# The second MLP's output product as seven block products, in a phase of its own per chunk

**Profile.** One profiled execution on the slowest core, in us unless ns is written; L12 is line 12 of the kernel. 1 busy time (PEld: TensorE's weight loads), 2 busy tenths in 40 slices (PEclk: granted clock), 3 DMA queues, 4 the chain that ended last, 5 costly groups with the idle time before them and its releaser, 6 DMA issues.

```text
span 968.3 us, 17365 instructions
## 1 busy us (share of the span) xinstructions
PE 945.9 (98%) x6016; PEld 841.7 (87%) x6016; DVE 588.6 (61%) x1193; ACT 421.2 (44%) x945; POOL 311.8 (32%) x366
## 2 busy tenths in 40 slices
PE   7889999999999999999999999999999999999998
PEld 5678888888888899999999999899888999999997
DVE  6678877766877675665768444446644456543344
ACT  4445546545644553544544433335322234433232
POOL 5948864221422175476574131112100002000000
PEclk9999999999999999999999999999999999999999
DMA  9522111111122134345346665555575555575631
GB/s 311 204 97 95 58 53 54 54 54 54 53 63 68 44 132 149 131 178 195 129 156 227 239 186 153 152 159 160 150 217 148 149 162 161 154 231 160 163 98 66
DMA packets 66172, 132.36 MB, mean 137 GB/s; under 512 B 7088, under 2 KB 7216, under 8 KB 66096
## 3 DMA queue, kind: packets, MB, share of 16 engines
q1 hardware_dynamic: 66096, 131.33, 43.1%
HBM read 104.56 MB, written 26.74 MB: 136 GB/s over the span
## 4 chain that ended last, share of the span: by engine, by line
PE 89%; DVE 3%; POOL 3%; ACT 2%; issue 1%; DMA 0%; POOLq 0%; DVEq 0%; SPq 0%; ACTq 0%
PE ps L1269 28%; PE ps L1271 27%; PE ps L1270 27%; POOL W L519 2%; PE ps L1188 1%; PE ps L1205 1%; PE ps L1343 1%; PE ps L1246 1%; PE ps L1222 1%; PE ps L1238 1%; PE ps L1225 1%; ACT L626 1%; DVE xs L967 0%; POOL vg_more L493 0%; ACT probd L626 0%
## 5 line engine op out<-in xcount | busy, mean ns | idle before, releaser
L1269 PE MATMUL ps<-xo,wu 128*128 128x384 f32 x504 | 168.6, 334 | 1.5 <-DVE gate_a L1093 1.5
L1270 PE MATMUL ps<-xo,wu 128*128 128x384 f32 x504 | 169.8, 337 | 0.0
L1271 PE MATMUL ps<-xo,wu 128*128 128x384 f32 x504 | 169.3, 336 | 0.0
L1269 PE MATMUL ps<-xs,W 128*128 128x384 f32 x384 | 133.6, 348 | 1.3 <-DVE xs L967 1.3
L1271 PE MATMUL ps<-xs,W 128*128 128x384 f32 x384 | 129.7, 338 | 0.0
L1270 PE MATMUL ps<-xs,W 128*128 128x384 f32 x384 | 129.2, 336 | 0.0
L1269 PE MATMUL ps<-W,ring 128*128 128x512 f32 x288 | 116.3, 404 | 0.0
L1271 PE MATMUL ps<-W,ring 128*128 128x512 f32 x288 | 113.4, 394 | 0.0
L1270 PE MATMUL ps<-W,ring 128*128 128x512 f32 x288 | 113.1, 393 | 0.0
L1269 PEld LDWEIGHTS ps<-xo,wu 128*128 128x128 f32 x504 | 94.6, 188 | 8.3 <-DVE gate_a L1093 1.8
L1270 PEld LDWEIGHTS ps<-xo,wu 128*128 128x128 f32 x504 | 94.5, 188 | 6.7
(11 more groups left out here) (132 smaller groups left out, 1712.6 us busy)
## 6 DMA issues: line engine op xcount, KB each, us to landing
wu<-wsplit SPq DMA_DIRECT2D x252, 256.0 KB, 2.9
wsplit<-wp SPq DMA_DIRECT2D x84, 256.0 KB, 2.0
W_raw<-w SPq DMA_DIRECT2D x8, 1024.0 KB, 13.9
qk<-qk SPq DMA_DIRECT2D x14, 576.0 KB, 4.0
gv<-wgv SPq DMA_DIRECT2D x12, 512.0 KB, 3.6
vw<-vwin SPq DMA_DIRECT2D x14, 384.0 KB, 3.1
out<-XY SPq DMA_DIRECT2D x18, 256.0 KB, 3.6
vg<-vgrp SPq DMA_DIRECT2D x26, 144.0 KB
```

The costliest lines, as they stand in the source:

```text
L1269: t_.matmul(dst, a_lo, b_hi, start=first, stop=False, skip_group_check=True)
L1270: t_.matmul(dst, a_hi, b_lo, start=False, stop=False, skip_group_check=True)
L1271: return t_.matmul(dst, a_hi, b_hi, start=False, stop=last, skip_group_check=True)
```

**Timings so far.**

| | before |
|---|---|
| median of 3 executions | 970.52 us |
| the profiled execution, its own time | 970.04 us |
| its span | 968.3 us |
| PE busy (instructions) | 945.9 us, 98% (6016) |
| DVE busy | 588.6 us, 61% (1193) |
| ACT busy | 421.2 us, 44% (945) |
| POOL busy | 311.8 us, 32% (366) |
| chain that ended last, share of PE | 89% |
| DMA queue 1 | 131.33 MB, 43.1% of 16 engines |
| wu<-wsplit | 252 loads of 256 KB, 2.9 us each to landing |
| wsplit<-wp | 84 stores of 256 KB, 2.0 us each to landing |

**Computes.**

```python
def _moe2_ref(x, w_gate, w_val, w_out, rms_g):      # x 2304 x 512, d_ff 1536
    rms = np.sqrt(np.mean(x * x, axis=-1, keepdims=True) + 1e-06)
    xn = x / rms * rms_g
    g = xn @ w_gate
    silu = g * (1.0 / (1.0 + np.exp(-g)))
    val = xn @ w_val
    return (silu * val @ w_out).astype(np.float32)
```

**Modification.** The output product takes the seven-product form as well: hidden features in pairs of tiles (even, odd) against the two halves of the 512 output columns and of the 768 tokens. The gated values of a chunk stay unsplit in `aa` (2 halves x 12 tiles). After the chunk's twelve tiles comes a phase of 7 x 6 products (`down2`), each two column blocks of three matmuls with 384 moving columns: the weight sums are stationary, so the output comes transposed, and the host turns it back. GpSimd makes the sums of the hidden values, ScalarE and VectorE split each operand into one of six buffers (`opd`), and seven products are put together in PSUM with three snapshots and four additions. `wo` and its splitting are gone; 42 more weight sums are made beside the first MLP (three a step instead of two, six buffers instead of three, three of seven low parts on VectorE), and stored and streamed like the others, 378 loads in all instead of 252. In the twelve tiles the products of two tiles are interleaved, on two pairs of banks, with no filler between them. The next chunk's input operands are split during the output phase.

```diff
-NWP = NP * F2
+HALF2 = F2 // 2
+NF = F2 + HALF2
+NWP = NP * NF
+NDN = NP * HALF2
+NITEM = NP * F2 + NDN
+OPD = 6
+NWPB = 6
+DVE_LOW = (0, 4, 5)
...
+    wpx = [[at(f"wpx{c}{i}", [P, 2, 256], F32R, xy_at + (c * 3 + i) * 2048) for i in range(3)] for c in range(ACH, NCH)]
-    wo = at("wo", [P, F2, 2, 512], F32R, slots_at + 20 * 4096)
-    ring2 = at("ring2", [P, 2, 2, 2, CH], F32R, xs_at + 5 * CH * 4)
+    aa = at("aa", [P, 2, F2, CH], F32, slots_at + 20 * 4096)
+    oa, ob, va, vb2 = (at(name, [P, 2, CH], F32, slots_at + 29 * 4096 + i * 2 * CH * 4) for i, name in enumerate(("out_a", "out_b", "low_a", "low_b")))
+    opd = at("opd", [P, OPD, 2, CH], F32R, xs_at + 5 * CH * 4)
+    gb_more = at("gate_b_more", [P, CH], F32, slots_at + 29 * 4096 + 3 * 2 * CH * 4)
+    gbs = (gb, gb_more)
...
-    CA, CB = ps[:, 1, 0:CH], ps[:, 2, 0:CH]
-    Y2 = [ps[:, i, :] for i in (3, 7, 0, 4, 5, 6)]
+    CA, CB = ([ps[:, b, 0:CH] for b in banks] for banks in ((1, 0), (2, 3)))
+    DA, DB, DC = ps[:, 4:6, 0:CH], ps[:, 6:8, 0:CH], ps[:, 1:3, 0:CH]
     def turn_bank(c, t):
-        return ps[:, 2, :] if c else ps[:, (3, 7)[t % 2], :]
+        return ps[:, 7, :] if c else ps[:, (3, 7)[t % 2], :]
...
+    def a_quarter(half, odd, q):
+        return aa[:, half, 2 * q + odd, :]
+    XO_AFTER = {8: 0, 12: 1, 16: 2, 20: 3, 24: 4, 28: 5, 32: 6}
...
+        def sum0(c, q):
+            hold(pool, opdlo_ready, NDN * c + q + 1)
+            hold(pool, b_done, F2 * c + 2 * q + 1)
+            g.tensor_tensor(a_quarter(0, 0, q), a_quarter(1, 0, q), a_quarter(0, 0, q), ALU.subtract).then_inc(sum0_ready, 1)
+            hold(pool, sum0_ready, HALF2 * c + q + 1)
+        def sum1(c, q):
+            d = 2 * HALF2 + q
+            hold(pool, prod_done, down_at(c, d - OPD) + 1)
+            hold(pool, b_done, F2 * c + 2 * q + 2)
+            g.tensor_tensor(opd_raw[:, d % OPD, 1, :], a_quarter(1, 1, q), a_quarter(0, 0, q), ALU.subtract).then_inc(sum1_ready, 1)
+        def sum4(c, q):
+            g.tensor_tensor(a_quarter(1, 0, q), a_quarter(1, 1, q), a_quarter(1, 0, q), ALU.subtract).then_inc(sum4_ready, 1)
+        def sum2(c, q):
+            hold(pool, opdlo_ready, NDN * c + HALF2 + q + 1)
+            g.tensor_tensor(a_quarter(0, 1, q), a_quarter(0, 1, q), a_quarter(1, 1, q), ALU.subtract).then_inc(sum2_ready, 1)
+            hold(pool, sum2_ready, 2 * (HALF2 * c + q) + 1)
+            g.tensor_tensor(a_quarter(0, 1, q), a_quarter(0, 1, q), a_quarter(0, 0, q), ALU.add).then_inc(sum2_ready, 1)
+        for f in range(NF):
             for p in range(NP):
                 if p < 4:
                     gate_sum(f, p)
-                weight_low(f, p)
-            if f == 5:
+                if PREP[p] not in DVE_LOW:
+                    weight_low(f, p)
+            if f == 7:
                 scale_y(ACH)
-            elif f == 9:
+            elif f == 14:
...
+        scale_y(LASTC)
+        for c in range(SC):
+            for q in range(HALF2):
+                sum0(c, q)
+            for q in range(HALF2):
+                sum1(c, q)
+            if c < SC - 1:
+                operand_low(c + 1, 1)
+            for q in range(HALF2):
+                sum4(c, q)
+            if c < SC - 1:
+                operand_low(c + 1, 3)
+            for q in range(HALF2):
+                sum2(c, q)
+            if c < SC - 1:
+                operand_low(c + 1, 5)
...
+        def inner_high(c, d):
+            o, q = divmod(d, HALF2)
+            if d >= OPD:
+                act.wait_ge(prod_done, down_at(c, d - OPD) + 1)
+            elif c:
+                act.wait_ge(prod_done, down_at(c - 1, NDN - OPD + d) + 1)
+            done = HALF2 * c + q + 1
+            if o == 0:
+                act.wait_ge(a_done, F2 * c + 2 * q + 1)
+                src = a_quarter(0, 0, q)
+            elif o == 1:
+                act.wait_ge(a_done, F2 * c + 2 * q + 2)
+                src = a_quarter(0, 1, q)
+            elif o == 2:
+                act.wait_ge(sum1_ready, done)
+                src = opd_raw[:, d % OPD, 1, :]
+            elif o == 3:
+                act.wait_ge(sum0_ready, done)
+                src = a_quarter(0, 0, q)
+            elif o == 4:
+                act.wait_ge(sum4_ready, done)
+                src = a_quarter(1, 0, q)
+            elif o == 5:
+                act.wait_ge(sum2_ready, 2 * done)
+                src = a_quarter(0, 1, q)
+            else:
+                src = a_quarter(1, 1, q)
+            a.activation(opd[:, d % OPD, 0, :], src, ACT.Copy).then_inc(opdhi_ready, 1)
+        def down_snapshot(c, k):
+            act.wait_ge(prod_done, down_at(c, 2 * HALF2 * k + HALF2 - 1) + 1)
+            if c:
+                act.wait_ge((c11_stored, c12_stored, c21_stored)[k], 16 * c)
+            a.activation((oa, ob, va)[k][:, :, :], DA, ACT.Copy).then_inc(dsnap_ready, 1)
+        for c in range(SC):
+            snapshot(F2 * c, 0)
+            if c == 0:
                 operand_high(0, 6)
-            if i == 1:
-                squares(LASTC)
-            if final:
-                operand_high(c + 1, 0)
...
+        def inner_low(c, d):
+            o, q = divmod(d, HALF2)
+            dve.wait_ge(opdhi_ready, NDN * c + d + 1)
+            lo = opd[:, d % OPD, 1, :]
+            half, odd = {0: (0, 0), 1: (0, 1), 3: (0, 0), 4: (1, 0), 5: (0, 1), 6: (1, 1)}.get(o, (0, 0))
+            src = opd_raw[:, d % OPD, 1, :] if o == 2 else a_quarter(half, odd, q)
+            v.tensor_tensor(lo, src, opd[:, d % OPD, 0, :].bitcast(F32), ALU.subtract).then_inc(opdlo_ready, 1)
+        def add_down(c, to, snapped, snap, bank, d, done):
+            dve.wait_ge(dsnap_ready, SC * c + snap + 1)
+            dve.wait_ge(prod_done, down_at(c, d) + 1)
+            v.tensor_tensor(to[:, :, :], snapped[:, :, :], bank, ALU.add).then_inc(done, 1)
+        for c in range(SC):
+            add_gate_a(F2 * c)
+            for f in range(F2):
+                i = F2 * c + f
+                if f:
+                    add_gate_b(i - 1)
+                if i == 1:
+                    copy_y(LASTC)
+                silu_a(i)
+                if i == 0:
+                    operand_low(0, 6)
+                if f:
+                    silu_b(i - 1)
+                    gated_b(i - 1)
+                if c < SC - 1 and TURN_F < f <= TURN_F + PT6:
+                    turn_out(c + 1, f - TURN_F - 1)
+                if c < SC - 1 and TURN_F + PT6 < f <= TURN_F + PT6 + 4:
+                    operand_sum(c + 1, f - TURN_F - PT6 - 1)
+                add_val_b(i)
+                gated_a(i)
+                if f >= F2 - OPD:
+                    inner_low(c, f - F2 + OPD)
+                if f + 1 < F2:
+                    add_gate_a(i + 1)
+            add_gate_b(F2 * c + F2 - 1)
+            silu_b(F2 * c + F2 - 1)
+            gated_b(F2 * c + F2 - 1)
+            for d in range(OPD, NDN):
+                inner_low(c, d)
+                if d == 3 * HALF2 - 1:
+                    add_down(c, oa, oa, 0, DB, 2 * HALF2 - 1, c11_done)
+                elif d == 6 * HALF2 - 1:
+                    if c:
+                        dve.wait_ge(c22_stored, 16 * c)
+                    add_down(c, vb2, va, 2, DB, 4 * HALF2 - 1, c22_done)
+                if c < SC - 1 and XO_AFTER.get(d - 2) in (0, 2, 4, 6):
+                    operand_low(c + 1, XO_AFTER[d - 2])
+            add_down(c, va, va, 2, DC, 6 * HALF2 - 1, c21_done)
+            add_down(c, ob, ob, 1, DB, NDN - 1, c12_done)
...
+        def first_products(c, f, o):
+            i = F2 * c + f
+            if i == 0:
+                pe.wait_ge(g_done, F1 * LASTC + F1 - 2 + o + NH)
+            elif i == 1:
+                pe.wait_ge(g_done, F1 * NCH + NH)
+                pe.wait_ge(turned, PT6)
+            elif o == 0:
+                pe.wait_ge(a_done, i - 1)
+            else:
+                pe.wait_ge(gb_ready, i - 1)
+            if f == 0 and c:
+                pe.wait_ge(c21_done, c)
+            product(c, f, o, (CA, CB)[o][i % 2], True)
+        def down2(c, d):
+            o, q = divmod(d, HALF2)
+            n = down_at(c, d)
+            if q == 0:
+                if o == 0:
+                    if c:
+                        pe.wait_ge(dsnap_ready, SC * c)
                     else:
-                        pe.wait_ge(out_act, len(ACT_OUT) * (c - 1) + t // 2 + 1)
-                elif t == 0:
-                    pe.wait_ge(turned, PT6)
-                elif t == 2:
-                    pe.wait_ge(g_done, F1 * NCH + NH)
-                elif t == TT:
-                    pe.wait_ge(y_copied, TT * NCH + TT)
-            cols = slice(col * P, col * P + P)
-            r = ring2[:, i % 2, half]
-            ins = three(Y2[t], r[:, 0, cols], r[:, 1, cols], wo[:, f, 0, :], wo[:, f, 1, :], f == 0, f == F2 - 1)
-            ins.then_inc(tile2_done, 1)
+                        pe.wait_ge(y_copied, TT * NCH + TT)
+                elif o == 1:
```

(233 more changed lines are left out.)

246 lines of the change are left out of this document (61 added, 185 removed).

**Predicted.** From about 535 us to the end TensorE was taken to bound the kernel, 99 to 100% busy at full clock. Sum: 970.5 - 19 - 1 + 5 + 1.5 = 957 us, range 949 to 967.

**Effect.** Change in run time: +0.83%.

The changed kernel took 978.27 us (median of 4 executions, 977.2 to 980.72) against 970.61 us: ratio 1.0083, 95% interval 1.0062 to 1.0105. The forecast was 957 us. The profiled execution has a span of 975.4 us, 7.1 us more than before.

A forecast was written before the change was run, and what follows sets the result against it.

The forecast's parts named there:

- The product costs 19 us less on TensorE: Output product, on TensorE's path: 648 matmuls of 512 columns, 151 us, become 756 of 384, 132 us; 19 us saved.
- the wait near the end: TensorE's wait behind the last gate, about 1 us near the kernel's end, goes because a whole phase now follows that gate.
- VectorE and ScalarE have room, with 49 and 36 us busy in 100 now: Second part of the kernel: both engines can take the added work; no time was charged for it there.
- GpSimd's sums come late, 5 us: Output phases: sums of about 1.05 us each are ready 1.5 to 4 us late in chunks 0 and 1, 5 us together.
- Weight preparation costs 1 to 2 us: Beside the first MLP: longer weight preparation, with more on VectorE, may cost 1 to 2 us; 1.5 entered the sum.
- The rival on the weight stream: Weight loads need 250 GB/s; at only 235, 378 loads take 422 us, not 397, ending near 980; slower overall: 0.09.

**Why the prediction was wrong.**

The forecast was 957 us, 13.5 faster; the kernel became 7.7 us slower, 978.3 against 970.6. The main cause: in the output phases GpSimd sums hidden values out of SBUF while VectorE subtracts operands of which both are in SBUF, and the two slow each other. VectorE's subtraction, which leaves the low part of an operand and is needed once per product, takes 1.38 us on average in a row of eight instead of 0.55, more than the 1.05 us that TensorE needs for a product, so TensorE waits for VectorE. With the sums left out the kernel took 952.0 us; with the same GpSimd operations on memory that nobody waits for it took 975.6; with GpSimd kept busy by memsets, which read nothing, 953.1. So the mutual slowing, and not sums that come late, cost some 23 us of the time.

The balance of the spans (975.4 - 968.3 = 7.1 us), by the starts of TensorE's matmuls and with the kernel that leaves the sums out as the measure:

- First MLP: the first product of the second starts at 537.7 instead of 532.3 us, +5.4.
- The part behind it took 436.0 us before (968.3 - 532.3) and takes 412.1 us without the sums (949.9 - 537.8), -23.9.
- The sums give back 11.0, 11.0 and 3.5 us in the three output phases, one per chunk (56.2, 56.2 and 48.8 us against 45.2, 45.2 and 45.3), +25.5. Together +7.0.

Point by point:

- "The product costs 19 us less on TensorE" (756 matmuls of 384 columns against 648 of 512) was right in mechanism; measured without the sums the whole second part gains 23.9 us. The 4.9 us above the sum hold the wait near the end that I put at 1 us, the rest was not taken apart.
- "VectorE and ScalarE have room, with 49 and 36 us busy in 100 now" is the step that failed, for VectorE. I read room from a share in a stretch where GpSimd was nearly idle (6.76 us busy in 100), and moved 24 GpSimd operations into the very phase that gives VectorE one such subtraction per product. At 0.55 us each the room is there (VectorE 12.96 of 20 us busy without the sums); at 1.38 it is not (20.00 of 20).
- "GpSimd's sums come late, 5 us" named the right engine and the wrong way. A sum took 1.20 to 1.37 us in the phases and 1.02 beside the tiles (I said 1.05), yet late sums are left with about 2.7 us (978.3 - 975.6). The loss was 25.5 us where I had 5.
- "Weight preparation costs 1 to 2 us": it cost 5.4. The added work itself is cheap: with the scaling of one chunk's rows moved behind the weight sums the start goes back to 533.0 us and the time to 973.7. So 4.7 of the 5.4 us came from one long GpSimd job (5 us), through ScalarE and VectorE, which work in order and held up TensorE.
- The rival on the weight stream (250 GB/s cannot be held) did not occur: 269 GB/s in a window of the output phase without sums, with TensorE at full pace. That its 980 us lie near the measured 978.3 is chance.

The trace of the kernel before held the warning. The same form of subtraction (one operand from a buffer in SBUF, minus its high part) took 0.83 us on average beside the first MLP, from 400 to 560 us, where GpSimd works, and 0.55 to 0.57 us beside the second, from 580 us, where it rests:

```profile
L971 DVE TENSOR_TENSOR ring<-ub,ring 128x384 fp32r<-128x384 f32 x32 | 26.5, 829 | 9.3 <-ACT ring L688 9.2
```

```profile
L1122 DVE TENSOR_TENSOR ring<-u_a,ring 128x384 fp32r<-128x384 f32 x33 | 18.7, 568 | 0.1
...
L1122 DVE TENSOR_TENSOR ring<-u_b,ring 128x384 fp32r<-128x384 f32 x33 | 18.2, 552 | 0.7 <-ACT ring L816 0.6
```

The change is worth keeping with its sums elsewhere. With them beside the tiles, in memory that the first rows have left, and with the scaling and the last chunk's squares moved, the kernel takes 950.96 us, 0.9794 of the kernel before (0.9778 to 0.981).

**What to carry to other kernels.**

Cost a VectorE operation with two SBUF inputs at its duration beside a busy GpSimd, not at the one beside an idle one, whenever the change puts both into the same stretch; here the factor was 2.5. Work for GpSimd that reads SBUF belongs where VectorE has slack or reads one input from PSUM, and when a phase asks one such operation per product of TensorE, the sums have to be made before it. A long job put among short ones of an engine that works in order can show up three hand-overs later (here GpSimd, ScalarE, VectorE, TensorE); moving it behind them cost nothing here and gave 4.6 us.

**What the runs showed of the hardware.**

- A VectorE operation with two SBUF inputs and a GpSimd operation that reads SBUF ran one at a time. With the sums on VectorE, its subtraction that started at 645.69 us, inside GpSimd's (645.33 to 647.28), ended at 647.69 us, 0.41 us behind it, and so took 2.00 us instead of 0.55. The Trainium skill (SBUF — State Buffer, "SBUF: two separate sides") says that whichever starts first gets the shared pair of ports for the whole instruction and the other fully blocks; the trace agrees in this hand-over.
- Over longer stretches both outcomes occurred. In the changed kernel the two took turns: VectorE's subtraction went from 0.55 to 1.36 us, GpSimd's sum from 1.02 to 1.37 us. With the sums on VectorE, a GpSimd subtraction of 768 columns took 10.13 us in the output phase of chunk 0 and 10.11 in that of chunk 1, instead of about 2, beside a series of VectorE operations without a gap. What decides between the two was not tested.
- A VectorE operation with one input in PSUM was not slowed: 942 and 943 ns for 768 columns beside GpSimd's sums, 945 and 946 without them.
- Waits of TensorE can cost clock as well. In the changed kernel, after a wait of 2.7 us that ended at 500.9 us, its matmuls of 384 columns started 0.32 us apart instead of 0.175 (1.2 instead of 2.4 GHz) until about 504.3 us, and the granted clock of that 20 us window was 0.91. Shorter waits did so only sometimes: about 1.3 us after a wait of 1.7 us that ended at 816.9 us the pace fell to 0.32 us until about 821.7 us (granted clock 0.96 in that window), while behind waits of 1.7 and 1.6 us that ended at 684.1 and 828.9 us it stayed at 0.175.
- With memsets in place of the sums, 16 DMA engines held 275 GB/s of 2 KB rows over 20 us at a share of 0.84, with no wait of TensorE for a load.
